# GpSimd takes unit 1's check behind unit 0's chunks, and writes the low halves of the first weights

### Which function is being tuned?

```python
# B, H, S, D = 4, 8, 768, 48; FF = 2048
mag = np.sqrt(a_re * a_re + a_im * a_im)
scale = np.minimum(mag, 0.999) / (mag + 1e-06)
a_re_n, a_im_n = (a_re * scale, a_im * scale)
for t in range(S):
    ar, ai = (a_re_n[:, :, t, :, None], a_im_n[:, :, t, :, None])
    new_re = ar * S_re - ai * S_im
    new_im = ar * S_im + ai * S_re
    kv = np.einsum('bhd,bhe->bhde', k[:, :, t], v[:, :, t])
    S_re, S_im = (new_re + kv, new_im)
    y[:, :, t] = np.einsum('bhd,bhde->bhe', q[:, :, t], S_re)
x = y.transpose(0, 2, 1, 3).reshape(B * S, H * D)
h = x @ w_in;  x = (np.maximum(h, 0.0) + np.log1p(np.exp(-np.abs(h)))) @ w_out
h = x @ w2_in; out = np.where(h > 0.0, h, np.exp(np.minimum(h, 0.0)) - 1.0) @ w2_out
```

### Which lines change?

All 16 subtractions of the first layer's weight pieces leave VectorE's program and go into GpSimd's: seven ahead of unit 0's checks, two ahead of the transfers of kT, one behind each of unit 0's three `general`, four behind the check of unit 1. That check, `check(CH)`, moves from ahead of the three `general` to behind them.

```diff
             chain = 0
+            def split(i):
+                stage, hi, lo = weight_parts(i)
+                pool.wait_ge(w_hi, i + 1)
+                PO.tensor_tensor(lo, stage, hi.bitcast(F32), ALU.subtract).then_inc(w_lo, 1)
+
+            for i in range(7):
+                split(i)
             for n in range(CH):
                 check(n)
+            for i in range(7, 9):
+                split(i)
             for part in PARTS[2:]:
                 for n in range(CH):
                     turn_k(n, part)
-            check(CH)
             for c in range(CH):
                 chain = general(c, chain)
+                split(9 + c)
+            check(CH)
+            for i in range(9 + CH, NPIECE):
+                split(i)
@@ VectorE
-            pieces = iter(range(NPIECE))
-            for whats, n_pieces in ((("r", "t", "s"), 1), (("sq",), 1), (("sgn", "h1", "h2", "mc"), 2),
-                                    (("pscan", "wrap1", "wrap2", "pcarry"), 2), (("lscan", "clamp", "lcarry", "least", "bad"), 1),
-                                    (("qd", "kd"), 2), (("qc", "qs", "kc", "ks"), 0), (("flag",), 0)):
+            for whats in (("r", "t", "s"), ("sq",), ("sgn", "h1", "h2", "mc"), ("pscan", "wrap1", "wrap2", "pcarry"),
+                          ("lscan", "clamp", "lcarry", "least", "bad"), ("qd", "kd"), ("qc", "qs", "kc", "ks"), ("flag",)):
                 if "h2" in whats:
                     dve.wait_ge(const_loaded, 48)
                 for n in range(CH):
                     for what in whats:
                         prepare(what, n)
-                for _ in range(n_pieces):
-                    split(next(pieces), weight_parts, w_hi, w_lo)
...
-                split(next(pieces), weight_parts, w_hi, w_lo)
...
-                rest = next(pieces, None) if u == 0 else None
-                if rest is not None:
-                    split(rest, weight_parts, w_hi, w_lo)
```

### What did one profiled run look like?

One profiled execution on the slowest core, in us unless ns is written; L12 is line 12 of the kernel. 1 busy time (PEld: TensorE's weight loads), 2 busy tenths in 40 slices (PEclk: granted clock), 3 DMA queues, 4 the chain that ended last, 5 costly groups with the idle time before them and its releaser, 6 DMA issues.

```text
span 1085.1 us, 16152 instructions
## 1 busy us (share of the span) xinstructions
PE 953.3 (88%) x6304; PEld 864.8 (80%) x6304; DVE 641.9 (59%) x1084; ACT 558.7 (51%) x893; POOL 36.8 (3%) x76
## 2 busy tenths in 40 slices
PE   0046559969999989999999999999999999999998
PEld 0035558869889989899999999888888888888886
DVE  6835476668677786777874457544534434444443
ACT  8425474664686667867664367532434233242332
POOL 0120010010100101001010000000000000000000
PEclk9996698989999999999999999999999999999999
DMA  7462072081370823707135035200101010010000
GB/s 259 141 126 72 6 87 97 19 150 59 52 161 19 147 70 49 167 20 116 56 47 84 1 110 162 65 1 1 59 1 59 1 33 25 1 59 1 30 1 30
DMA packets 35681, 71.67 MB, mean 66 GB/s; under 512 B 4208, under 2 KB 20720, under 8 KB 35568
## 3 DMA queue, kind: packets, MB, share of 16 engines
q1 hardware_dynamic: 32304, 60.90, 21.7%
q0 software_dynamic: 3264, 9.44, 6.4%
HBM read 42.01 MB, written 9.44 MB: 47 GB/s over the span
## 4 chain that ended last, share of the span: by engine, by line
PE 72%; DMA 10%; DVE 7%; issue 5%; ACT 4%; POOL 1%; SPq 0%; ACTq 0%; DVEq 0%; POOLq 0%
PE hps L1054 10%; PE acc L1074 10%; PE hps L1056 10%; PE hps L1055 10%; PE acc L1076 10%; PE acc L1075 10%; DMA kT<-kq 8%; PE aps L1005 5%; PE aps L1034 4%; PE aps L1027 2%; POOL kT L563 1%; PE aps L1009 1%; ACT L590 1%; DMA kT<-t_d 1%; DMA stage<-w_in_dram 1%
## 5 line engine op out<-in xcount | busy, mean ns | idle before, releaser
L898 DVE SCALAR_TENSOR_TENSOR sp<-hps,sp 128x384 f32<-128x384 f32 (+1 forms) x224 | 136.3, 608 | 60.8 <-ACT sp L684 51.7
L691 ACT ACTIVATE sp<-hps 128x512 f32<-128x512 f32 x96 | 57.5, 599 | 222.4 <-PE hps L1056 222.4
L909 DVE TENSOR_SCALAR gh<-sp 128x512 fp32r<-128x512 f32 x96 | 41.0, 427 | 202.1 <-PE acc L1076 202.1
L1005 PE MATMUL aps<-qT,kT 96*128 96x128 f32 x384 | 59.9, 309 | 98.7 <-DMA kT<-kq 89.1
L1005 PEld LDWEIGHTS aps<-qT,kT 96*128 96x128 f32 x384 | 56.9, 221 | 101.6 <-issue 90.9
L1074 PE MATMUL acc<-gh,wb_h 128*128 128x384 f32 x384 | 134.5, 350 | 3.1 <-DVE gl L912 2.3
L1076 PE MATMUL acc<-gh,wb_l 128*128 128x384 f32 x384 | 128.8, 336 | 0.0
L1075 PE MATMUL acc<-gl,wb_h 128*128 128x384 f32 x384 | 128.7, 335 | 0.0
L1074 PE MATMUL acc<-gh,wa_h 128*128 128x512 f32 x288 | 112.0, 389 | 0.0
L1075 PE MATMUL acc<-gl,wa_h 128*128 128x512 f32 x288 | 112.0, 389 | 0.0
L1076 PE MATMUL acc<-gh,wa_l 128*128 128x512 f32 x288 | 112.0, 389 | 0.0
(11 more groups left out here) (131 smaller groups left out, 2026.2 us busy)
## 6 DMA issues: line engine op xcount, KB each, us to landing
stage<-w_in_dram SPq DMA_DIRECT2D x16, 384.0 KB, 4.0
stage<-w_out_dram SPq DMA_DIRECT2D x16, 384.0 KB, 3.4
vs<-v_in_dram SPq DMA_DIRECT2D x24, 224.0 KB, 2.9
qq<-qT_in_dram SPq DMA_DIRECT2D x8, 576.0 KB, 4.0
kq<-kT_in_dram SPq DMA_DIRECT2D x8, 576.0 KB, 5.2
y<-y_sb SPq DMA_DIRECT2D x24, 192.0 KB, 7.0
x_in<-y SPq DMA_DIRECT2D x6, 768.0 KB, 5.5
out_dram<-y_sb SPq DMA_DIRECT2D x18, 256.0 KB, 2.3
```

Source lines behind the costliest of these rows:

```text
L898: V.scalar_tensor_tensor(whole, hps[g % 3][:, 0:width(u)], 0.0, whole, ALU.max, ALU.add).then_inc(g_sum, 1)
L1005: last = MM(ps[:, h * P:(h + 1) * P], kT[0:D2, i * HG + h, at_time(c)], qT[0:D2, i * HG + h, at_time(c)], start=True, stop=True)
```

### How fast was the old version?

| | |
|---|---|
| time, median of 3 runs | 1087.39 us (1083.75 to 1088.04) |
| the profiled execution | 1087.18 us, span 1085.1 us |
| TensorE busy | 953.3 us (88%) |
| VectorE busy | 641.9 us (59%) |
| ScalarE busy | 558.7 us (51%) |
| GpSimd busy | 36.8 us (3%) |
| TensorE busy, 0 to 125 us | 34.1 us |
| TensorE busy, 300 to 1085 us | 771.3 us of 785 |

### What did the forecast say?

In the first 125 us TensorE bounds nothing and waits for operands; behind that it is nearly full. Gains 8.7 + 5 + 0.9 + 2 = 16.6 us, taking 1087.4 to 1071 us, range 1063 to 1081.

### Did it help?

Change in run time: -0.27%.

| | before | after |
|---|---|---|
| median of 22 runs | 1087.03 us (1082.41 to 1091.34) | 1083.87 us (1080.3 to 1087.85) |
| ratio | 1 | 0.9973, 95% interval 0.9961 to 0.9984 |
| the profiled execution | 1087.18 us, span 1085.1 | 1087.85 us, span 1085.8 |
| TensorE busy | 953.3 us | 953.8 us |
| VectorE busy | 641.9 us | 647.8 us |

The kernel is 3.2 us faster where 16 were forecast. The profiled execution of after happens to be the longest of its 22, 4.0 us above the median, so single times of its trace can lie some microseconds late; where that matters, the trace of a kernel that is the same up to attention is put beside it.

A forecast was written before the change was run, and what follows sets the result against it.

The forecast's parts named there:

- The removed wait: Before the first layer-one matmul: with unit 1's check behind the chunks, the x_final wait goes and first softplus comes 8.7 us earlier.
- TensorE should keep it: Behind the first 125 us: TensorE is nearly full there, so the summed gain of 16.6 us should last to the end.
- Attention 5 us earlier: Before first attention: subtraction pairs of 1.7 us and a 3.6 us VectorE idle wait go; 5 us counted of up to 8.
- The second part of that step: Ahead of first attention: GpSimd's issue of kT, with ScalarE's chain, becomes the limit, so 5 us counted of up to 8.
- 0.9 us from the early preparation: Tail of the early preparation: one split leaves VectorE there, gaining 0.9 us.
- 2 us from unit 0's steps: Unit 0's steps: four splits leave VectorE, so unit 1's preparation gets its kT away earlier, gaining about 2 us.
- The other side: GpSimd subtractions take several microseconds and slow VectorE; attention about 10 us later, kernel 1093 us; chance 0.03 slower by over 0.5%.

### Why was the prediction wrong?

**The outcome and its main cause.** The change was to gain 16 us by two things and gained 3.2. The moved check did what was forecast: with it alone the kernel takes 1078.2 us against 1087.1. The subtractions on GpSimd, forecast as a gain of about 8 us, are a loss of 6: with them alone it takes 1093.4 us. The main cause is that a subtraction on GpSimd holds VectorE up while it runs, 1.8 us for the 0.95 us that VectorE is spared, so giving it away costs more than it frees. With seven subtractions put on GpSimd whose results no engine uses, beside an unchanged VectorE program, the time rises from 1078.2 to 1084.1 us. A smaller part is GpSimd's queue: two subtractions stand in it ahead of the transfers of kT that attention waits for.

**The removed wait: right.** The forecast was that the first layer-one matmul waits for x_final, which GpSimd counts up behind the check of unit 1, that this goes, and that the first softplus then follows ScalarE's `exp_up`, 8.7 us earlier. With the check moved alone the matmul starts at 104.31 us instead of 120.38 and the softplus is at 115.65, 0.5 us behind the check and right behind `exp_up` (114.58, 1.16 us long), instead of 123.64. That is 8.0 us in one trace; in the median it is 8.9.

**"TensorE should keep it": right.** The time from the last issue of unit 1's kT to the end is 933.5 to 935.8 us in all eight traces, whether that issue comes at 141 or at 155 us: what is won or lost ahead of it is kept.

**Attention 5 us earlier: the step that failed, in its sign.** The forecast took VectorE's subtractions off the chain at their full length, 1.7 us a pair, and took VectorE's own instructions as unchanged. In the changed kernel's trace a `TENSOR_SCALAR` of 128x384 takes 1.71 us beside a GpSimd subtraction and 0.41 without one, and the three `bad` of unit 0, VectorE's flags that GpSimd's checks reduce, come at 40.25, 42.32 and 44.39 us instead of 35.84, 38.33 and 40.40. Attention starts 5 us later (71.0 against 65.8 us) with the subtractions alone, in the shortest of its executions, and 8 later in the longest of the whole change. With subtractions 0 to 8 back on VectorE it starts at 65.8 us again, and the time is 1079.5.

The Trainium skill, "SBUF — State Buffer", section "Who interferes with whom", says that a VectorE instruction with two SBUF inputs contends with a GpSimd instruction that reads SBUF, that one in a mode that uses both ports contends with GpSimd and the one issued second "fully blocks", and that a copy, a cast or a `tensor_scalar` can be in such a mode. The trace agrees: both kinds were held up, a `TENSOR_SCALAR` (0.41 to 1.71 us) and a `TENSOR_TENSOR` (0.56 to 2.20 us). It goes the other way too: GpSimd's subtraction at 133.15 us starts beside a `TENSOR_TENSOR` of VectorE and takes 2.94 us instead of 1.8. The Trainium skill, "GPSIMD Engine Reference", section "Engine selection", puts a two-input elementwise operation on GpSimd at about twice VectorE's time; here it is 1.8 us against 0.95, which agrees.

**The second part of that step.** The forecast took GpSimd's order to cost nothing ahead of the kT transfers, apart from its issue. Subtractions 7 and 8 stand there between the checks and the issue. The chain of waits of the changed kernel (start us, length us, what) names them:

```profile
45.56 0.82 ACT wa_h L718
46.39 6.13 issue
52.52 1.80 POOL wa_l L571
54.32 2.08 POOL wb_l L571
56.39 0.80 POOL kT L563
```

The high half was ready at 46.4 us, and the subtraction started 6.1 us later. The two run beside VectorE's turning of q and k and hold that up too (2.20 and 2.15 us for instructions of 0.56). SyncE's copies of qT stand in its queue behind the load of weight piece 14, which waits for subtraction 8, so they start at 56.79 us instead of 50.20. With only 0 to 6 back on VectorE attention is still 3.2 us late and the time is 1082.6; with only 7 and 8 back it is 6.2 us late and the time 1082.7. Against the 1079.5 us with all nine back, either part alone costs some 3 us and both cost 4.3. How much of the second part is GpSimd's idle time and how much the hold-up was not taken apart.

**0.9 us from the early preparation and 2 us from unit 0's steps: not there.** The first was to come from one subtraction off the end of unit 1's early preparation, the second from four off VectorE behind it. From the start of attention to `exp_up` it is 48.0 us before and 48.1 with only the check moved. With the subtractions alone it is 47.1, which has the 0.9 us, but with both changes it is 49.2, and 47.6 to 48.6 with some of them back on VectorE: nothing of it can be told from the spread of single traces. The second term was mis-sized at 2 us and is about 0. From the first softplus to the last issue of unit 1's kT it is 26.5 us before and 25.8 after; with only the check moved, and all subtractions on VectorE, it is 25.4. Four of GpSimd's subtractions stretch four of VectorE's instructions there, in this way (timelines of the changed kernel, GpSimd and VectorE):

```profile
131.36 1.82 POOL L571 TENSOR_TENSOR wb_l<-stage,wb_h 128x768 fp32r<-128x768 f32 x1 [7.18 <-issue]
133.15 2.94 POOL L571 TENSOR_TENSOR wa_l<-stage,wa_h 128x768 fp32r<-128x768 f32 x1
```

```profile
131.40 3.00 DVE L859 TENSOR_TENSOR kq<-kq,t_c 128x1152 f32<-128x1152 f32 x1
134.32 2.00 DVE L919 CAST gh<-sp 128x384 fp32r<-128x384 f32 x1
```

In before, the same two instructions take 1.35 and 0.36 us:

```profile
132.66 1.35 DVE L847 TENSOR_TENSOR kq<-kq,t_c 128x1152 f32<-128x1152 f32 x1
133.93 0.36 DVE L907 CAST gh<-sp 128x384 fp32r<-128x384 f32 x1
```

**The other side.** The prediction named the failing mechanism as its strongest rival, GpSimd slowing VectorE while it subtracts, and gave 9 in 100 to every outcome that is not faster by over 0.5%. For that rival it put attention 10 us later and the whole kernel at 1093 us, 6 above before. Attention was 5 to 8 us later and a subtraction took 1.8 us, not several; the check's gain of 8.9 us stayed beside it, so the whole ended 3.2 us below before.

### What carries over to other kernels?

Do not count an elementwise operation moved from VectorE to GpSimd as time freed on VectorE: where VectorE is busy beside it, count a hold-up there of up to GpSimd's duration (here up to 1.8 us for 0.95 spared), and give it to GpSimd only where VectorE has idle time beside it. Before GpSimd takes work, follow what stands behind it in its queue and, by way of the buffers that it frees, in the queues that load them. Two changes put together should be timed apart: here one alone gives 1078.2 us, and both give 1083.9.

### What was not expected of the hardware?

- GpSimd's first subtraction behind a partition reduction starts late, though the reduction is recorded at 0.4 to 1.0 us: 7.28 us of idle time behind the one at 44.64 in the changed kernel, 7.18 behind the one at 123.80. The same is seen with the issues of 18 kT parts in between: where subtraction 9 is the first behind the reductions (0 to 8, or 7 and 8, on VectorE), it starts 8.41 and 8.93 us behind the last kT issue, and where 7 and 8 had already run since the reductions, 1.11 us behind it. Whether an issue would be late too, no trace tells, as none comes sooner than 9.9 us behind a reduction with no subtraction in between. This looks like a price for changing from one kind of GpSimd operation to another; no run isolates it.
- Two kernels that are the same up to attention, the changed one and the one with the subtractions alone, start it at 74.05 and 70.96 us in their profiled executions. Of that, 1.0 us is there already at the last `bad` (44.39 and 43.37) and 0.6 in GpSimd's idle time ahead of subtraction 7 (7.28 and 6.67). What makes the other 1.5 us was not tried; the share of DMA time between 60 and 70 us is above 1 in both.
